# Rebuilding the opening of a fused attention and two-layer MLP kernel: key sums, q loads, value loads and masks, row sums in PSUM, and a piecewise wait for x

**Profile.** How to read it: one execution, slowest core, us unless ns; L and a number is a source line. 1 busy time by engine, 2 the same in 40 slices (tenths; PEclk the granted TensorE clock), 3 DMA queues, 4 the chain that set the end, 5 groups by cost and what they waited for, 6 DMA issues and landing times.

```text
span 1707.7 us, 17885 instructions
## 1 busy us (share of the span) xinstructions
PE 1677.3 (98%) x7668; PEld 1392.3 (82%) x7668; DVE 768.4 (45%) x1197; ACT 496.2 (29%) x816; POOL 183.9 (11%) x133
## 2 busy tenths in 40 slices
PE   4999999999999999999999999999999999999998
PEld 3888888888888888888888888888888888888887
DVE  7666656575665647555443323222232323232322
ACT  3533232323333233232343222222222222222221
POOL 4730202020020202001044000000000000000000
PEclk8999999999999999999999999999999999999999
DMA  9102011110201121010223010101010101010000
GB/s 314 62 28 86 29 50 38 53 62 29 86 28 50 37 78 38 0 50 1 74 99 124 0 50 1 50 0 50 0 50 0 50 0 50 1 50 1 25 1 25
DMA packets 40208, 77.71 MB, mean 46 GB/s; under 512 B 3264, under 2 KB 3264, under 8 KB 40128
## 3 DMA queue, kind: packets, MB, share of 16 engines
q1 hardware_dynamic: 40128, 76.56, 13.3%
HBM read 57.67 MB, written 18.87 MB: 45 GB/s over the span
## 4 chain that ended last, share of the span: by engine, by line
PE 98%; POOL 1%; SPq 1%; DMA 0%; DVE 0%; issue 0%; ACT 0%; POOLq 0%
PE acc_ps L453 46%; PE h_ps L445 33%; PE att_ps L445 7%; PE score_ps L445 6%; PE score_ps L490 1%; PE att_ps L469 1%; PE score_ps L469 1%; PE att_ps L481 1%; PE att_ps L490 0%; PE score_ps L491 0%; SPq L284 0%; DMA v_raw<-v 0%; POOL v_raw L391 0%; POOL prob L413 0%; PE score_ps L481 0%; PE att_ps L491 0%
## 5 line engine op out<-in xcount | busy, mean ns | idle before, releaser
L453 PE MATMUL acc_ps<-g_hi,wout_hi 128*128 128x512 f32 x1152 | 454.2, 394 | 0.0
L453 PE MATMUL acc_ps<-g_hi,wout_lo 128*128 128x512 f32 x1152 | 449.0, 390 | 0.0
L453 PE MATMUL acc_ps<-g_lo,wout_hi 128*128 128x512 f32 x1152 | 448.8, 390 | 0.0
L445 PE MATMUL h_ps<-x_hi,win_hi 128*128 128x512 f32 x828 | 328.7, 397 | 1.4 <-DVE x_lo L816 1.4
L445 PE MATMUL h_ps<-x_hi,win_lo 128*128 128x512 f32 x828 | 322.9, 390 | 0.0
L445 PE MATMUL h_ps<-x_lo,win_hi 128*128 128x512 f32 x828 | 322.6, 390 | 0.0
L730 DVE TENSOR_TENSOR h_ps<-h_ps,bent 128x512 f32<-128x512 f32 x207 | 144.5, 698 | 272.1 <-ACT bent L603 206.1
L453 PEld LDWEIGHTS acc_ps<-g_hi,wout_lo 128*128 128x128 f32 x1152 | 216.2, 188 | 46.1
L453 PEld LDWEIGHTS acc_ps<-g_hi,wout_hi 128*128 128x128 f32 x1152 | 216.3, 188 | 43.9 <-issue 0.8
L453 PEld LDWEIGHTS acc_ps<-g_lo,wout_hi 128*128 128x128 f32 x1152 | 216.6, 188 | 43.4
L719 DVE TENSOR_TENSOR g_lo<-h_ps,g_hi 128x512 fp32r<-128x512 f32 x207 | 143.0, 691 | 125.6 <-ACT g_hi L607 124.9
(11 more groups left out here) (128 smaller groups left out, 1488.5 us busy)
## 6 DMA issues: line engine op xcount, KB each, us to landing
stage<-kT SPq DMA_DIRECT2D x16, 576.0 KB, 4.9
q_sb<-qT SPq DMA_DIRECT2D x9, 1024.0 KB, 5.1
x2T_scratch<-out_sb SPq DMA_DIRECT2D x9, 1024.0 KB, 4.1
x_lo<-x2T_scratch SPq DMA_DIRECT2D x9, 1024.0 KB, 7.3
yT<-out_sb SPq DMA_DIRECT2D x9, 1024.0 KB, 5.1
win_raw<-w_in SPq DMA_DIRECT2D x8, 1024.0 KB, 6.0
wout_raw<-w_out SPq DMA_DIRECT2D x8, 1024.0 KB, 7.8
stage<-v SPq DMA_DIRECT2D x7, 1024.0 KB, 5.8
```

The costliest lines, as they stand in the source:

```text
L445: last = nc.tensor.matmul(h_bank(j, layer), w[:, c, j * P:(j + 1) * P], x_[:, c, :], start=(c == 0 and i == 0), stop=(c == KT - 1 and i == 2))
L453: last = nc.tensor.matmul(acc_ps[:, m, :], w[:, j, m * P:(m + 1) * P], g[:, j % GRING, :], start=(j == 0 and i == 0), stop=(j == FT - 1 an ...
```

**Timings so far.**

| what | value |
|---|---|
| median of 3 runs | 1709.38 us (1709.0 to 1709.51) |
| the profiled execution | 1709.42 us, span 1707.7 us |
| PE busy | 1677.3 us (98%) |
| DVE, ACT, POOL busy | 768.4, 496.2, 183.9 us |
| mean granted TensorE clock | 0.994 of full speed |
| first matmul of layer 1 | 42.75 us after the span's start |

**Computes.**

```python
# q, k, v: (8, 8, 576, 64); pool = 8, so 72 keys for each head
k_p = k.reshape(B, H, 72, 8, D).mean(axis=3)
v_p = v.reshape(B, H, 72, 8, D).mean(axis=3)
scores = scale * np.matmul(q, k_p.transpose(0, 1, 3, 2))
scores = scores - np.max(scores, axis=-1, keepdims=True)
attn = np.exp(scores)
attn = attn / (np.sum(attn, axis=-1, keepdims=True) + 1e-09)
out = np.matmul(attn, v_p)            # then 4608 tokens x 512
x = gate1(out @ w_in) @ w_out         # 512 -> 2048 -> 512
x = (h - np.tanh(h)) @ w_out2,  h = x @ w_in2
```

**Patch.** Seven edits, all of them in the opening or in instructions that the opening shares with the later units:

1. `pool_k` sums all 128 partitions of a half into a new tile `k_sum` (two instructions in place of four). ACT copies its four diagonal pieces into `k_diag` (`place_k`, four copies of 64 partitions for each unit).
2. q of unit 0 is loaded in two halves of 256 columns: one ahead of the values, one behind them.
3. The host lays the values out, tails included, as 128 rows of 3072 numbers for each batch; they are loaded in two DMAs in place of 17. `halve_v` takes the four whole tiles first, then the two tails: six instructions in place of three.
4. `place_v` goes. `round_v` on ACT multiplies `v_sum` with the mask columns while it rounds (10 instructions in place of 2); in the opening, five of them stand between the exponentials of chunks 2 and 3. `split_v` on DVE multiplies and subtracts in one (10 instructions in place of 3).
5. In unit 0, the row sums are written to unused columns of PSUM bank `acc_ps[:, 1]`, and `add_eps` reads them from there.
6. The first `first_product` waits for `x1_split` once for each of its four chunks of x, not once for all four.
7. SP waits for `k_reduced` and `v_summed`, which come earlier than `k_pooled` and `v_split`, before it loads over `stage`.

```diff
-            load_q(0)
+            half_q = T // 2
+            sp.dma_start(q_sb[:, :, 0:half_q], qT_v[:, :, 0:half_q]).then_inc(q_first_loaded, 16)
             load_v(0)
+            sp.dma_start(q_sb[:, :, half_q:T], qT_v[:, :, half_q:T]).then_inc(q_loaded, 16)
...
                 raw = v_raw(b)
-                sp.dma_start(raw[:, 0:PAIRS * VE].rearrange("p (i e) -> p i e", i=PAIRS),
-                             v_rows[b, 0:P]).then_inc(v_loaded, 16)
-                for i in range(2):
-                    for g, half in enumerate(TAIL_HALF[i]):
-                        for a in range(2):
-                            r0 = g * GROUP + a * TAIL
-                            sp.dma_start(raw[r0:r0 + TAIL, (PAIRS + i) * VE:(PAIRS + i + 1) * VE],
-                                         v_rows[b, P:, 2 * half + a]).then_inc(v_tail_loaded, 16)
+                sp.dma_start(raw[:, 0:PAIRS * VE], v[b, :, 0:PAIRS * VE]).then_inc(v_loaded, 16)
+                sp.dma_start(raw[:, PAIRS * VE:VRAW], v[b, :, PAIRS * VE:VRAW]).then_inc(v_tail_loaded, 16)
...
+                for part, tiles in enumerate([slice(0, PAIRS), slice(PAIRS, VTILES)]):
+                    pool.wait_ge([v_loaded, v_tail_loaded][part], 16 * (b + 1))
...
                 for c in range(KT):
+                    if first:
+                        pe.wait_ge(x1_split, c + 1)
...
-                if k == 0:
+                if n == 0 and k == 0:
+                    pe.wait_ge(q_first_loaded, 16)
+                if n == 0 and k < GROUPS:
+                    pe.wait_ge(k_pooled, k + 1)
+                if n == 0 and k == GROUPS * CHMAX // 2:
+                    pe.wait_ge(q_loaded, 16)
...
+            def place_k(b, half):
+                act.wait_ge(k_reduced, 2 * b + half + 1)
+                cs = slice(2 * half, 2 * half + 2)
+                for e in range(2):
+                    rows = slice(e * DH, (e + 1) * DH)
+                    last = nc.scalar.copy(k_diag[rows, b % 2, cs, e * KEYS:(e + 1) * KEYS], k_sum[rows, cs])
+                last.then_inc(k_pooled, 1)
...
-            def round_v(b):
-                act.wait_ge(v_placed, 3 * (b + 1))
-                nc.scalar.copy(v_hi[:, b % 2], v_full(b)[:, :, 0])
-                nc.scalar.copy(v_tail[:, b % 2], v_full(b)[:, :, 1]).then_inc(v_hi_done, 1)
+            def round_v(b, heads=(0, 1)):
+
+                act.wait_ge(v_summed, b + 1)
+                for e in heads:
+                    cols = slice(e * DH, (e + 1) * DH)
+                    nc.scalar.mul(v_hi[:, b % 2, :, cols], v_sum[:, 0:PAIRS, :], own[:, e:e + 1])
+                    for p in range(PAIRS):
+                        half, a = divmod(p, 2)
+                        last = nc.scalar.mul(v_tail[:, b % 2, p, cols], v_sum[:, PAIRS + half, :],
+                                             own_tail[:, half, a, e:e + 1])
+                if 1 in heads:
+                    last.then_inc(v_hi_done, 1)
...
             for c in range(len(chunks(0))):
                 for g in range(GROUPS):
                     exponent(0, c, g)
-            round_v(0)
+                if c == 2:
+                    act.wait_ge(own_filled, OWN_STEPS)
+                    round_v(0, [0])
+            round_v(0, [1])
...
+            def sums_of(n, c):
+
+                at_ = HG * KEYS + c * HEADS
+                return acc_ps[:, 1, at_:at_ + HEADS] if n == 0 else row_sum[:, c, :]
```

More of the change, by code:

```diff
@@ L43 @@
 VTILES = PAIRS + 2
-VTAIL_LOADS = 2 * (P // GROUP)
 VE = POOL * DH
@@ L118, in build @@
         ident = sb("ident", [P, P])
+        k_sum = sb("k_sum", [P, PAIRS, KEYS])
         own = sb("own", [P, 2])
@@ L383, in halve_v @@
             def halve_v(b):
-                pool.wait_ge(v_loaded, 16 * (b + 1))
-                pool.wait_ge(v_tail_loaded, 16 * 2 * VTAIL_LOADS * (b + 1))
+                if b > 0:
+                    pool.wait_ge(v_split, b)
                 raw = v_raw(b).rearrange("p (i e) -> p i e", i=VTILES)
[L387 to L391, removed]
+                for part, tiles in enumerate([slice(0, PAIRS), slice(PAIRS, VTILES)]):
+                    pool.wait_ge([v_loaded, v_tail_loaded][part], 16 * (b + 1))
+                    for level, w in enumerate([VE // 2, VE // 4]):
+                        if level > 0:
+                            pool.wait_ge(v_halved, 4 * b + 2 * part + 1)
+                        nc.gpsimd.tensor_tensor(raw[:, tiles, 0:w], raw[:, tiles, 0:w], raw[:, tiles, w:2 * w],
                                                 ALU.add).then_inc(v_halved, 1)
-                    else:
-                        nc.gpsimd.tensor_tensor(v_sum[:], raw[:, :, 0:width], raw[:, :, width:2 * width],
-                                                ALU.add).then_inc(v_summed, 1)
+                    pool.wait_ge(v_halved, 4 * b + 2 * part + 2)
+                    last = nc.gpsimd.tensor_tensor(v_sum[:, tiles], raw[:, tiles, 0:DH], raw[:, tiles, DH:2 * DH], ALU.add)
+                last.then_inc(v_summed, 1)
             def normalise(n, c):
@@ L439, in _, with first_product @@
         def _(pe):
-            def first_product(j, layer, x=None):
+            def first_product(j, layer, x=None, first=False):
                 xh, xl = (x_hi, x_lo) if layer == 1 else (x2_hi[x], x2_lo[x])
@@ L670, in block_body @@
                         nch = len(chunks(att))
+                        if s == 1 and att < BATCH:
+                            place_k(att, 0)
+                            place_k(att, 1)
                         if 0 <= s - 3 < nch:
@@ L744, in pool_k @@
                 cs = slice(2 * half, 2 * half + 2)
[L745 to L760, removed]
+                nc.vector.tensor_reduce(k_sum[:, cs], kr[:, cs], AX_X, ALU.add).then_inc(k_reduced, 1)
@@ L762, in split_v @@
             def split_v(b):
                 dve.wait_ge(v_hi_done, b + 1)
[L764 to L769, removed]
+                for e in range(2):
+                    cols = slice(e * DH, (e + 1) * DH)
+                    nc.vector.scalar_tensor_tensor(out=v_lo[:, b % 2, :, cols], in0=v_sum[:, 0:PAIRS, :],
+                                                   scalar=own[:, e:e + 1], in1=v_hi[:, b % 2, :, cols].bitcast(F32),
+                                                   op0=ALU.mult, op1=ALU.subtract)
+                    for p in range(PAIRS):
+                        half, a = divmod(p, 2)
+                        rows = slice(HI_LO[half] * GROUP, (HI_LO[half] + 1) * GROUP)
+                        last = nc.vector.scalar_tensor_tensor(out=v_tail[rows, b % 2, p, cols],
+                                                              in0=v_sum[rows, PAIRS + half, :],
+                                                              scalar=own_tail[rows, half, a, e:e + 1],
+                                                              in1=v_tail[rows, b % 2, p, cols].bitcast(F32),
+                                                              op0=ALU.mult, op1=ALU.subtract)
@@ L879, in _ @@
             dve.wait_ge(zeroed, 1)
-            for piece in range(4):
-                pool_k(0, piece)
+            pool_k(0, 0)
+            pool_k(0, 1)
             units = [(c, g) for c in range(len(chunks(0))) for g in range(GROUPS)]
@@ L928 @@
     from concourse.bass_utils import run_bass_kernel_spmd
+    rows = v.reshape(BATCH, PAIRS, PAIR_ROWS, VE)
+    v_main = rows[:, :, 0:P].transpose(0, 2, 1, 3)
+    tails = rows[:, :, P:].reshape(BATCH, 2, GROUP, VE)
+    v_tails = [np.concatenate([tails[:, half] for half in halves], axis=1)[:, :, None] for halves in TAIL_HALF]
     arrays = {
```

50 lines of the change are left out of this document (24 added, 26 removed).

**Forecast.** The opening's two chains, values on POOL and scores on DVE, were taken to bound the kernel. Gains of 4.0 (mix), 1.5 (wait for x) and 0.3 (clock), 5.8 us in all, take 1709.42 to 1703.6; range 1700.6 to 1706.2.

**Effect.** The kernel needs nearly the same time, 0.39% less.

| | before | after |
|---|---|---|
| median of 6 runs each | 1708.99 us (1706.95 to 1709.51) | 1702.05 us (1700.47 to 1703.68) |
| profiled execution, span | 1709.42, 1707.7 us | 1703.49, 1701.8 us |
| first product of layer 1 | 42.75 us | 36.97 us |
| from there to the end of the span | 1664.9 us | 1664.8 us |

The ratio is 0.9961, with a 95% interval of 0.9951 to 0.997: 6.7 us faster, 5.1 to 8.4; the medians themselves lie 6.9 us apart. Three of the six runs of before are the ones shown at the start; with all six its median is 1708.99. In the profiled executions the difference is 5.93 us, and the first product comes 5.78 us earlier, so all but 0.15 us of it lies in the opening, as the last row of the table says.

What follows compares the result with a forecast made beforehand.

Steps and rivals of the forecast that it cites:

- What bounds it: Opening, first 42.75 us: values on POOL and scores on DVE are chains of nearly equal length; both must shorten.
- Loads: Opening DMAs, new order at 390 GB/s: whole value tiles by 10.3 us, second half of q landed at 13.0.
- Keys: Key sums in the opening: two reductions from 4.84 to 7.6 us in place of four, gain 2.7 shrinking to 1.1.
- Row sums: Unit 0 on DVE: `add_eps` stops waiting for POOL, 0.19 us each in place of 970 ns, 3.1 us saved.
- Values on POOL: Halving of the values in six instructions takes 7.0 us, 10.3 to 17.3, hidden since the first reciprocal ends at 18.3.
- Rounding: Value rounding on ACT, 1.4 us a head; DVE's ten splits alternate with POOL until 27.0; mix at 29.25, 4.0 gained.
- Wait for x: PE ahead of layer 1's first product: nine products cover the wait for the fourth chunk, all 1.5 us gained.
- Clock: Granted clock during the first mixes: rises about as long after them as before, some 6.2 us; 0.3 us gained.
- rival 1: Clock rises with the first mixes, as PE's work is denser: 2.4 us gained in place of 0.3, 1701.5; chance 0.17.
- 2 (no hindrance): POOL and DVE don't hinder each other on the short splits, or these are shorter: mix at 28.0, 1702.3; chance 0.09.
- 5 (no effect of PSUM): Row sums in PSUM do nothing, `add_eps` still waits for POOL: mix near 31, 1705.5; chance 0.06.
- 3 (DVE keeps the interface): DVE holds the interface shared with POOL through all ten splits: mix at 30.3, 1704.7; chance 0.06.

Runs made afterwards that it cites:

- B1: Kernel before, with only the row sums of unit 0 placed in PSUM; profiled execution 1709.40 us.
- B2: Kernel before, with only the values loaded in two DMAs in place of 17, halving still in three instructions; profiled execution 1708.54 us.
- B3: Kernel before, with both the two value loads and the row sums of unit 0 in PSUM; profiled execution 1703.96 us.
- A4: Changed kernel with a tiny exponential as ACT's first instruction, so that the table loads early; profiled execution 1702.35 us.
- A8: Changed kernel with 31 unread transposes of the identity in PE's idle time between scores and first mix; median of five 1701.36 us.
- A1: Changed kernel with the row sums of unit 0 back in SBUF; profiled execution 1704.63 us.
- A6: Changed kernel; ACT also copies the summed values of unit 0 into PSUM, where the splits read them; median of five 1700.70 us.
- A2: Changed kernel with one wait for all four chunks of x ahead of the first product again; profiled execution 1704.09 us.
- A9: Changed kernel with early table load, splits reading values from PSUM, and added PE transposes together; median of five 1700.38 us.

**Why the prediction held.**

The forecast was 1703.6 in the profiled execution's own time; it was 1703.49. The median was 1702.05, lower by 1.4: inside the stated range of 1700.6 to 1706.2, but below the forecast's own range of 1702.4 to 1705.0. So the agreement within 0.1 us is luck. The six runs of this kernel spread over 3.2 us and the profiled one is the second slowest; a profile of the same code gave 1702.29. What held is the account: 4.05 us at the mix, 1.4 for x and 0.3 between mix and product, against 4.0, 1.5 and 0.3.

- **What bounds it.** Right. Two chains that must shorten together: B1 and B2 moved the mix by under 0.1 us, B3 by 3.0.
- **Loads.** The second half of q was put at 13.0 and landed at 13.69; POOL began at 11.03, not at 10.3. With it the maxima of unit 4 came at 15.09, not at 14.5. The order of loads worked as forecast; what the sum lacked is that landings scatter by 1 us. In the other seven traces with this order of loads the maxima came between 14.07 (A4) and 15.00 (A8), on both sides of 14.5, and POOL began between 10.45 and 10.94.
- **Keys.** 5.08 to 7.87 against 4.84 to 7.6. What I had not seen is the table load, which moved behind the wait for the first key sum and made score unit 0 start at 8.58 and not at 7.6. It cost nothing here (A4), because q came later still.
- **Row sums.** 0.159 us against 0.19, and 6.9 us from the maxima to the last reciprocal against 7.1. The 3.1 us put on this term are borne out on the kernel before: in B1, with the maxima of unit 4 at the same 15.59, the last reciprocal ended 3.2 us sooner. A1 shows the mechanism, and that in the changed kernel the edit is worth 1.9 us to the last reciprocal and 1.5 to 1.8 at the mix.
- **Values on POOL.** 11.03 to 18.08, 7.05 us against 7.0. The late start cost nothing, since the first reciprocal ended at 18.87.
- **Rounding.** ACT's 256 columns took 0.49 us and its 64 columns 0.33, 1.4 us a head with their overlap, as assumed. The splits ran from 22.06 to 26.95 against 21.65 to 27.0. Two errors nearly cancelled: undisturbed they take 2.9 us, not 2.4, and they met POOL's instructions three times, but lost 1.9 us by it, not 2.9. POOL ended at 25.68 against 25.4, the mix came at 29.23 against 29.25. The exclusive lock of the Trainium skill (SBUF — State Buffer, "SBUF: two separate sides") agrees with A6, where splits with one SBUF input met no wait of 1 us any more.
- **Wait for x.** 1.5 us, as predicted (A2).
- **Clock.** 0.3 us were taken. From mix to product, without the wait of before, it was 8.1 us and became 7.7. But this term is not a constant of the kernel: it was 7.7 in one profile of the same code and 6.8 in the next, with the rise near 34.2 and near 32.0. That is rival 1 in part, and probably why the median is 1.4 us below the profiled execution: of the six runs, the two slowest (1703.49, the profiled one, and 1703.68) have a mean granted clock of 0.995, the three fastest (1700.47, 1700.51, 1701.92) 0.997. The runs that were only timed have no trace of the opening that would show where.
- **Rivals.** 1 (an earlier clock) came in part, as just said; 2 (no hindrance) and 5 (no effect of PSUM) fell with the trace after and A1; 3 (DVE keeps the interface) fell, since POOL's instructions lay between DVE's; 4 (q as late as 15.7) did not come, although q was 0.7 us late; 6 (slower blocks) fell, since the rest of the span is the same within 0.15 us and PE waits nowhere in it.

**What to carry to other kernels.**

When two chains of nearly equal length meet, each edit alone can measure as nothing, as here: try the pair before dropping either. A tiny instruction that takes a microsecond may be waiting for something that has no semaphore in the code, as `add_eps` did; see what the other engines end at the instant at which it ends. With a run-to-run spread as large as the gain sought, compare instants in the traces, relative to the last common event, rather than single times, and look at the granted clock before crediting an edit with a time.

**What the runs showed of the hardware.**

- VectorE and GpSimd took turns, whole instructions at a time, where VectorE's instruction had only SBUF operands and was `tensor_scalar` or had two tensor inputs: 1.14 us for eight numbers (A1), 1.41 in place of 0.48 us for 256 columns (the profile after). With the first source in PSUM the same shapes didn't wait in any run here (0.15 to 0.17 us for the eight numbers, 0.99 to 1.00 us for the four short splits in A6 and A9).
- The activation table load took 1.28 us ahead of ScalarE's first compute instruction. Where a single wait stands in front of that instruction, the load ran at 0.81 us without heeding it (the kernel before, whose wait ended at 13.7, and A4, whose wait for `zeroed` ended at 2.1). Where two waits stand there, as in the changed kernel, it ran behind both, at 6.51. That the number of waits decides it is read from these cases and was not tried by itself.
- The granted clock rose at different moments in runs of the same code (34.2 and 32.0 us), behind the same instructions of PE; from mix to product that made 7.7 and 6.8 us. In A8 it fell to the lower level near 24.7 in spite of the added transposes, until near 28.1; in B3 it rose near 28.6 without them.
